# New order of the first 288 rows in a two-layer attention and MLP kernel: group sums on GpSimd, group scores in three banks, filler matmuls, padded rows, and an earlier split of layer 2's first rows

**Profile.** One profiled execution on the slowest core, in us unless ns is written; L12 is line 12 of the kernel. 1 busy time (PEld: TensorE's weight loads), 2 busy tenths in 40 slices (PEclk: granted clock), 3 DMA queues, 4 the chain that ended last, 5 costly groups with the idle time before them and its releaser, 6 DMA issues.

```text
span 946.1 us, 14913 instructions
## 1 busy us (share of the span) xinstructions
PE 902.5 (95%) x5767; PEld 841.2 (89%) x5767; DVE 606.3 (64%) x1069; ACT 441.7 (47%) x1077; POOL 321.4 (34%) x147
## 2 busy tenths in 40 slices
PE   7968779999999999999999799999999999999998
PEld 5768779999999999999989689899899998999997
DVE  2576756767667665655234477777776777777765
ACT  3557445463545545554456633533533534434433
POOL 2578967858596685857100000000000000000000
PEclk9979989999999999999999899999999999999999
DMA  9833204142312223100055310100200200100000
GB/s 246 294 139 130 80 1 143 68 130 80 131 59 89 76 68 105 43 26 1 2 170 155 112 37 1 43 26 1 67 1 1 68 1 1 67 1 1 34 1 34
DMA packets 24130, 64.56 MB, mean 68 GB/s; under 512 B 2454, under 2 KB 9622, under 8 KB 24060
## 3 DMA queue, kind: packets, MB, share of 16 engines
q1 hardware_dynamic: 24060, 63.62, 20.8%
HBM read 54.17 MB, written 9.44 MB: 67 GB/s over the span
## 4 chain that ended last, share of the span: by engine, by line
PE 83%; POOL 7%; DMA 3%; DVE 3%; issue 2%; ACT 1%; SPq 0%; POOLq 0%; ACTq 0%; DVEq 0%
PE bank L1172 21%; PE bank L1186 21%; PE bank L614 18%; PE bank L645 18%; POOL prod L373 3%; POOL w_lo L674 2%; POOL prod L419 2%; DMA vg<-in_v_grp 1%; DMA w_raw<-in_w 1%; PE bank L251 1%; PE bank L515 1%; PE bank L580 1%; PE bank L440 1%; PE bank L562 1%; DVE w_lo L674 1%
## 5 line engine op out<-in xcount | busy, mean ns | idle before, releaser
L614 PE MATMUL bank<-x_hi,w_hi 128*128 128x288 f32 x512 | 159.0, 311 | 14.0 <-DVE g_lo L634 6.5
L419 POOL TENSOR_TENSOR prod<-sc,vt 128x1344 f32<-128x1344 f32 x42 | 134.0, 3206 | 75.8 <-DVE sc L407 68.0
L614 PE MATMUL bank<-x_lo,w_hi 128*128 128x288 f32 x512 | 153.2, 299 | 0.0
L614 PE MATMUL bank<-x_hi,w_lo 128*128 128x288 f32 x512 | 153.1, 299 | 0.0
L645 PE MATMUL bank<-g_hi,w_hi 128*128 128x288 f32 x512 | 151.6, 296 | 0.0
L645 PE MATMUL bank<-g_hi,w_lo 128*128 128x288 f32 x512 | 151.5, 296 | 0.0
L645 PE MATMUL bank<-g_lo,w_hi 128*128 128x288 f32 x512 | 151.3, 296 | 0.0
L634 DVE TENSOR_TENSOR g_lo<-bank,g_hi 128x288 fp32r<-128x288 f32 x128 | 58.4, 456 | 142.2 <-ACT g_hi L629 142.1
L373 POOL TENSOR_TENSOR prod<-qt,kt 128x1344 f32<-128x1344 f32 x42 | 130.5, 3112 | 48.4 <-DVE sc L380 25.8
L926 ACT ACTIVATE sp_abs<-bank 128x384 f32<-128x384 f32 x96 | 47.1, 490 | 200.7 <-PE bank L1172 200.6
L1172 PE MATMUL bank<-x_hi,w_hi 128*128 128x384 f32 x384 | 130.6, 340 | 8.5 <-DVE x_lo L1081 6.4
(11 more groups left out here) (101 smaller groups left out, 1617.8 us busy)
## 6 DMA issues: line engine op xcount, KB each, us to landing
w_raw<-in_w SPq DMA_DIRECT2D x32, 512.0 KB, 5.0
kt<-in_k_loc SPq DMA_DIRECT2D x7, 960.0 KB, 4.9
vt<-in_v_loc SPq DMA_DIRECT2D x7, 960.0 KB, 4.7
kg<-in_k_grp SPq DMA_DIRECT2D x16, 288.0 KB, 3.8
qg<-in_q_grp SPq DMA_DIRECT2D x16, 288.0 KB, 3.1
vg<-in_v_grp SPq DMA_DIRECT2D x16, 288.0 KB
x_scratch<-ys SPq DMA_DIRECT2D x32, 144.0 KB, 3.4
x_raw<-x_scratch SPq DMA_DIRECT2D x6, 768.0 KB, 4.9
```

What stands on the lines that cost most here:

```text
L419: nc.gpsimd.tensor_tensor(dst, pb, win, ALU.mult).then_inc(prod_ready[m % 2], 1)
L614: last = nc.tensor.matmul(h_ps[f % 2][:, 0:NT], w[:, f, wc], x[:, T % 2, kc], start=(kc == 0 and i == 0), stop=(kc == KC - 1 and i == 2))
```

**Timings so far.**

| | us |
|---|---|
| median of three runs | 946.60 (942.06 to 947.65) |
| the profiled execution, its own time | 948.02 |
| its span, first to last instruction | 946.1 |
| TensorE busy | 902.5 (95%) |
| VectorE busy | 606.3 (64%) |
| ScalarE busy | 441.7 (47%) |
| GpSimd busy | 321.4 (34%) |

**Computes.**

```python
B, H, S, D = 4, 8, 576, 64          # attention; then 2304 rows of 512
q_d, k_d, v_d = means of 4 neighbouring rows of q, k, v      # 144 groups
out_up    = repeat(softmax(q_d k_d^T / 8) v_d, 4)
out_local = softmax(q k^T / 8 where |i - j| < 4) v           # a window of 7
x = (out_up + out_local), heads side by side                 # 2304 x 512
h = maximum(x @ moe_w_in, 0);   x2 = (h * h) @ moe_w_out     # 512 -> 2048 -> 512
h = x2 @ moe2_w_in;             y = softplus(h) @ moe2_w_out
```

**Modification.**

- **Prologue.** The sums of four are made by GpSimd, two additions for each pair of heads (`first_pool`, `first_pool_v`). The 64 identity matmuls of `first_sums` and the four copies behind them go, and so do four `pool_v` on VectorE. `mask0` and the identity are rounded once to float32r (`first_masks`), so the mask is added by a float32r matmul. Group scores of the first four pairs rotate through banks 6, 7 and 4, each head by itself, and their weights have buffers of their own (`pd0`, `pdT0`, two deep). Each engine's order is written anew. TensorE gets 44 filler matmuls of 128x128 with the identity (`keep_busy`).
- **Loads.** q and k of a pair come in one transfer (`qk_grp`), v's rows are padded from 72 to 80 and from 102 to 112. The first inputs of all four pairs now stand ahead of the window inputs of tile 1 and of the weights. `LATE` is 9 instead of 10.
- **Tiles 0 to 2.** VectorE makes six of layer 1's low parts (4, 6, 8, 10, 12, 14) instead of three. `x_split_lo(T + 1)` stands behind two, four and five `score_mult` of the tile after next for T = 0, 1, 2, instead of behind all six. The softmax of tiles 1 and 2 comes in steps 3 and 4 instead of 1 and 2.
- **Layer 2's start.** Its first rows are loaded at the start of tile 7 and split in its step 3. `W2_LAG` is 4 instead of 2. `softplus_parts(0, 1)` comes ahead of tile 7's output copies.

```diff
-        LATE = 10
+        LATE = 9
...
-        LO_DVE = (9, 11, 13)
+        LO_DVE = (4, 6, 8, 10, 12, 14)
...
+        def first_pool(pool, j):
+            pool.wait_ge(first_qk[j], 16)
...
+            two = qk_first[:, j].rearrange("p s (g f) -> p (s g) f", f=2)
+            half = pairs0[:].rearrange("p s g -> p (s g)")
+            nc.gpsimd.tensor_tensor(half, two[:, :, 0], two[:, :, 1], ALU.add).then_inc(pairs0_ready, 1)
+            pool.wait_ge(pairs0_ready, j + 1)
+            two = pairs0[:].rearrange("p s (g f) -> p (s g) f", f=2)
+            nc.gpsimd.tensor_tensor(qk0[:, j].rearrange("p s g -> p (s g)"), two[:, :, 0], two[:, :, 1],
+                                    ALU.add).then_inc(qk0_pooled, 1)
+
+        def first_pool_v(pool, j):
...
+        def first_masks(a):
+            a.wait_ge(ident_done, 2)
+            nc.scalar.activation(ident_r[0:BQ], ident[0:BQ, 0:BQ], ACT.Copy).then_inc(mask0_rounded, 1)
+            a.wait_ge(mask0_done, 2)
+            nc.scalar.activation(mask0_r[0:BQ], mask0[0:BQ], ACT.Copy).then_inc(mask0_rounded, 1)
+
+        def keep_busy(pe, times):
+            for _ in range(times):
+                nc.tensor.matmul(X0[:, 0:P], ident[:], ident[:], start=True, stop=True)
...
+        def pair_view(n, e):
+            bank = (d_ps, t_ps, psum[4])[(2 * n + e) % 3 if n < KC else e]
...
-        W2_LAG = 2
+        W2_LAG = 4
... (SP)
             first_load(0)
+            sp.dma_start(v0[0:BKR], v_first).then_inc(v0_loaded, 16)
+            first_load_v(0)
             first_load(1)
-            sp.dma_start(v0[0:BK], v_first).then_inc(v0_loaded, 16)
-            first_load_v(0)
+            first_load(2)
             first_load_v(1)
-            first_load(2)
-            local_load_qk(1)
-            weight_load(sp, 0, w1)
             first_load(3)
             first_load_v(2)
             first_load_v(3)
+            local_load_qk(1)
...
+                    if T == TILES - 1:
+                        sp.wait_ge(x_ready, KC * (TILES - 1))
+                        sp.wait_ge(ys_stored, 16 * KC * (TILES - 2))
+                        load_x2(0)
... (GpSimd)
+            for T in range(TILES - 1):
+                x_at = min(2 * T + 2, NPROD) if T < 2 else 5 if T == 2 else NPROD
+                for i in range(NPROD):
+                    if i == x_at:
+                        x_split_lo(pool, T + 1)
+                    if T + 2 < TILES:
+                        score_mult(pool, T + 2, i)
... (ScalarE)
+                    if T == TILES - 1 and f == 3:
+                        split_x2(0)
...
             slot(TILES - 1)
-            split_x2(0)
             softplus_parts(0, 0)
+            weight_hi(a, FC - W2_LAG, 1)
+            softplus_parts(0, 1)
             output_copy(a, TILES - 1)
... (VectorE)
+                    if T == 0 and 1 <= s < 4:
+                        score_sum(dve, 1, s + 2)
...
-                    if T == 0 and s in (5, 7, 10):
-                        weight_lo(dve, LO_DVE[(5, 7, 10).index(s)], 0, w_lo_dve)
+                    if T == 0 and s in (0, 2, 5, 7, 9, 11):
+                        weight_lo(dve, LO_DVE[(0, 2, 5, 7, 9, 11).index(s)], 0, w_lo_dve)
... (TensorE)
+            keep_busy(pe, 7)
             first_scores(pe, 0)
+            keep_busy(pe, 3)
             pair_scores(pe, 0)
...
```

More of the change, by code:

```diff
@@ L728, in _ @@
             first_load_v(3)
-            for f in range(1, 5):
+            local_load_qk(1)
+            for f in range(3):
                 weight_load(sp, f, w1)
@@ L732, in _ @@
             pair_load_v(KC)
+            for f in range(3, 5):
+                weight_load(sp, f, w1)
             local_load_v(1)
@@ new lines, in _ @@
+            pair_max(dve, 2, (1,))
+            first_split_lo(dve, 0)
+            pair_up(dve, 0)
+            first_max(dve, 3)
+            first_turn_copy(dve, 2)
+            pair_max(dve, 3, (0,))
+            pair_norm(dve, 2)
+            first_norm(dve, 3)
+            pair_max(dve, 3, (1,))
+            first_split_lo(dve, 1)
+            pair_up(dve, 1)
+            first_turn_copy(dve, 3)
+            pair_norm(dve, 3)
+            first_split_lo(dve, 2)
+            pair_up(dve, 2)
@@ new lines, in _, with split_x2 @@
+            score_sum(dve, 1, 0)
+            score_sum(dve, 1, 1)
+            first_split_lo(dve, 3)
+            pair_up(dve, 3)
+            pool_qk(dve, KC)
+            pool_v(dve, KC)
+            score_sum(dve, 1, 2)
+            def split_x2(i):
+                for kc in range(KC):
+                    dve.wait_ge(x2h_ready, KC * i + kc + 1)
+                    nc.vector.tensor_tensor(x2_lo[:, kc], x2_raw[:, kc], x2_hi[:, kc].bitcast(F32),
+                                            ALU.subtract).then_inc(x2_ready, 1)
@@ new lines, in slot @@
+                    if T == TILES - 1 and s == 3:
+                        split_x2(0)
+                    if T == 0 and 1 <= s < 4:
+                        score_sum(dve, 1, s + 2)
+                    if T == 1 and s < 4:
+                        score_sum(dve, 2, s + 2)
+                    if T == 2 and s < 2:
+                        score_sum(dve, 3, s + 4)
+                    if local:
+                        if T < 4 and s == (3, 3, 1, 0)[T]:
+                            softmax_max(dve, T + 1)
+                        if s == (4 if T < 2 else 2 if T == 2 else 1):
+                            softmax_norm(dve, T + 1)
+                        first = 6 if T < 2 else 4 if T == 2 else 3
+                        if first <= s < first + NPROD:
+                            value_sum(dve, T + 1, s - first)
+                        add = 11 if T < 2 else 10
+                        if add <= s < add + NTC:
+                            local_add(dve, T + 1, s - add)
@@ L1121, in _ @@
             pe.wait_ge(ident_done, 2)
-            first_sums(pe, 0)
+            keep_busy(pe, 7)
             first_scores(pe, 0)
+            keep_busy(pe, 3)
             pair_scores(pe, 0)
-            for j in range(1, KC):
-                first_sums(pe, j)
-                first_scores(pe, j)
-                first_turn(pe, j - 1)
-                pair_turn(pe, j - 1)
-                first_x(pe, j - 1)
-                pair_scores(pe, j)
-            first_turn(pe, KC - 1)
-            pair_turn(pe, KC - 1)
-            first_x(pe, KC - 1)
+            keep_busy(pe, 6)
+            first_scores(pe, 1)
+            keep_busy(pe, 4)
+            first_turn(pe, 0)
+            keep_busy(pe, 1)
+            pair_scores(pe, 1, (0,))
+            keep_busy(pe, 4)
+            first_scores(pe, 2)
+            keep_busy(pe, 2)
+            pair_turn(pe, 0)
+            keep_busy(pe, 3)
+            pair_scores(pe, 1, (1,))
+            first_x(pe, 0, 5)
+            first_turn(pe, 1)
+            pair_turn(pe, 1)
+            pair_scores(pe, 2)
+            first_scores(pe, 3)
+            first_turn(pe, 2)
+            pair_scores(pe, 3, (0,))
+            first_x(pe, 1, 0)
+            pair_turn(pe, 2)
+            pair_scores(pe, 3, (1,))
+            first_turn(pe, 3)
+            first_x(pe, 2, 4)
+            pair_turn(pe, 3)
+            first_x(pe, 3, 5)
             hidden_in(pe, 0, 0)
```

463 lines of the change are left out of this document (228 added, 235 removed).

**Estimate beforehand.** GpSimd was taken to bound up to 131 us (the prologue before 61.3), low clock 130 to 140, layer 2's start 480 to 546. Span 946.1 - 26.1 - 1.5 - 15 = 903.5, so 904 as median, range 891 to 921.

**After the run.** The kernel now needs 3.9% less time.

The changed kernel takes **908.7 us** as a median of 4 runs (907.0 to 910.3), the kernel before 944.8 on the same chip (942.1 to 947.7). The ratio is 0.9607, with a 95% interval of 0.9574 to 0.964. The forecast was 904. The profiled execution took 910.3, its span is 908.5.

The account below looks back on a forecast made before the run.

Parts of the forecast that it names:

- The first term: End of tile 0: tile 1's first matmul begins at 105 us, 26.1 us earlier than before.
- the 1.5: Start of tile 1: TensorE starting at full clock, counted at half, 1.5 of 3.0 us.
- case A: The forecast itself: tile 1 starts between 99 and 111 us, kernel time 897 to 911; chance 58%.
- The prologue, 38.2: Prologue: ScalarE's 22.8 us of work, started at 6.4 with 8.4 waiting; last `x_lo` ends at 38.2, before 61.3.
- GpSimd's additions: Prologue: 2.1 to 2.3 us per q/k sum, 1.9 to 2.0 per v sum, done at 25.3 within old waiting.
- Rival C: Prologue: GpSimd's work or its loads are dearer, additions at twice the price end at 42; 912 to 921 us; chance 20%.
- Tile 0, the step that failed most: Tile 0: GpSimd's row of work, with value products from 66.7 us, ends in `x_lo`; tile 1 begins at 105.
- The sum of 905: Tile 0: by the full shared-port blocking rule, chunk 6's low part costs 3.2 us, not 1.9, making the total 905.
- Rival E: Tiles 1 and 2: each tile's `x_split_lo` comes late for TensorE, making the kernel slower, about 957 us; chance 3%.
- Layer 2's start: 16.3 for 15: Layer 2's start: early load, split and longer lag remove waits and low clock, 15 of 16.5 us; bounds 9 and 16.5.
- Rival D: Layer 2's start: late weight or softplus holds TensorE as before, gain only 0 to 6 us; 913 to 919; chance 6%.
- Rival B: Tile 0: TensorE's own work sets the pace, ending at 91 us; kernel time 890 us; chance 12%.

Follow-up runs that it names:

- the second trace: The changed kernel run again with no edit, on another chip, against the kernel before: 908.6 us, ratio 0.9603; its trace has a span of 907.1 us.

**Why the prediction was right, and where it was off by five.**

**The sum held to 5 us because its terms missed in both directions.** Against 26.1 + 1.5 + 15 = 42.6 stand 18.3 + 3.0 + 16.3 = 37.6. The first term, tile 1's start, was 7.8 too high; the two others were 1.5 and 1.3 too low, and the 1.5 had been even odds. The time lies inside the 897 to 911 of case A, but its condition (tile 1 between 99 and 111) failed narrowly in both traces, with 112.8 and 111.4.

**The prologue, 38.2: off by 7.5 in one trace and 4.0 in the other.** ScalarE's row of work, on which the sum goes, was right: 23.1 us for 22.8. It started 1.6 us late (1.3 in the second trace), and it waited 14.2 us (11.0) for the forecast 8.4. The excess is in the two waits for the last two `first_x`: 3.3 and 4.5 us (2.2 and 2.2), where the forecast had 1.9 for the last. Most of the late start has two parts: pair 0's q and k were there at 5.0, not 4.3, and its twelve score matmuls took 1.34 us and not the 0.77 of full clock. In the second trace they came at 5.5 and took 0.77. Pair 1 arrived as forecast (10.2 for 10.5).

The step that failed is that the fillers were taken for covers of waits, at no cost and no gain, and the clock for full. The clock fell behind 30 us, where no fillers stand until the last two `first_x`; that low stretch is about half of the miss, and in the second trace it lasts only some 4 us. And the last two blocks stand on the path, some 3 us by the estimate above, though the forecast had said that where an operand comes early a block costs its own length. Nor is a filler 0.3 us: the first seven took 3.35, and all 44 took 15.8 for the forecast 12.

**GpSimd's additions: right in kind, cheaper in size.** 1.8 and 1.7 us for 2.1 to 2.3 and 1.9 to 2.0. They were done at 22.9, not 25.3, and took up the old wait of 18.3 us. Rival C, at twice the price, is out.

**Tile 0, the step that failed most: 105 became 112.8.** The lengths up to the last product were right. From the end of the prologue to pair 5's sum it was 14.1 us (forecast 15.3 and 1), from there to the first value product 11.4 (12.2), GpSimd's stretch behind it, to the last score product, 35.8 (36.1). Of the 7.8 us, 4.4 are the value products' later start, which comes from the prologue. The other 3.4 stand at the end, and here the path was wrong. I let tile 1 begin behind GpSimd's `x_lo`. It began behind TensorE, which still had 7.5 us of tile 0 to do after the last local turn. Half of the 3.4 is that path by itself: 39.8 us for 38.3 even where nothing holds the last turn. The other half, 1.7, is chunk 14's low part, which held that turn.

I had priced the meetings on the shared port as 0.94 us on GpSimd, which was right (7.26 for two products of 3.1). On VectorE's side only chunk 6 had a price, 1.9 us, and chunk 14's 4.2 stood nowhere in the sum. The rule of the full block was in the text, and I applied it to chunk 6 alone, which in this trace met a product just before its end and was the shortest of the six (1.57 us). The sum of 905 was nearer for another reason than its own. I had also misread the rows: I took the 1.93 us at 84.10 in the earlier trace rows for a case against the rule, but the product behind it starts at 84.89. GpSimd's own low part ahead of it (from 82.54, 2.41 us long) still had 0.8 us to run, and 0.8 and 1.2 are just about the 1.93.

**That these waits are too small to be bought off in the time** was not foreseen either way. Six kernels with edits at this place have their first `x_lo` of tile 1 between 105.8 and 109.5 (109.9 and 108.4 in the two traces without), and their intervals all overlap that of the changed kernel. In no trace does TensorE wait for that `x_lo`: tile 1 always begins right behind TensorE's own work of tile 0. That is why avoiding chunk 14's wait brings 1.7 us in the traces and no more.

**Tile 1's cold start: 3.0 for 1.5.** The clock was at 1.00, so the coin fell on the good side. That is luck and no forecast.

**Tiles 1 to 6: as forecast.** One wait of 0.3 us. Rival E had nothing.

**Layer 2's start: 16.3 for 15.** No wait and no low clock; undone, it costs 14 to 18. Rival D is out.

**Rival B (TensorE paces tile 0)** did not come: TensorE waited 10.2 us between 45 and 113.

**The parts, each undone alone:** layer 2's start 14 to 18 us, sums on GpSimd 6.5, fillers 5.6, padded rows 3.5 to 5. The rest of the 36, `first_sums` gone and the new order, was not undone by itself; what the parts would give together can't be added from these.

**What to carry to other kernels.**

Price a two-input VectorE operation beside a busy GpSimd at up to its own length plus one whole GpSimd instruction, and look who waits for it. Try padded row counts for the first loads of a kernel (72 to 80 and 102 to 112 here), since everything in the queue behind them arrives later. Put fillers where TensorE waits, and not between operands that are there and the matmuls that want them. Where the prologue moves by 3.5 us of itself, read a later edit from a point behind it, and in several traces.

**What the runs showed of the hardware.**

- **The granted clock can read 1.00 while matmuls have their low-clock lengths.** Without fillers the column shows 1.00 up to 50 us, yet the twelve score matmuls take 1.34 us for 0.77, and the eight of L376 take 2.13 for 1.14. The changed kernel's first trace has pair 0's twelve at 1.34 too, in a window that reads 1.00. The length of a known group is the surer sign.
- **The low stretch in the prologue is not the program's alone.** The same instructions ran with 0.52 in 30 to 46 us in one execution and 0.89 in another. A single trace of a prologue says little about an edit worth 3 us.
- **A VectorE low part and a GpSimd instruction don't run side by side: one waits for the other's end.** Who waits in a near tie can't be told from the recorded starts. Chunk 14's low part took 4.17 us beginning at 99.84, with a product at 99.85, and 1.22 us in the run with pair 5's load moved, beginning at 99.17, with a product at 99.18.
- **GpSimd's additions of every second element** cost 2.0 to 2.4 ns for each output, as its other operations do (2.3 for a low part): no cost of the stride shows.
